# A chunked recurrence ahead of two MLPs: U turned together with V by transposes, V's load moved ahead of L's trip, and 128-column weight blocks

## The chip, the cores and the metric

One core of a Trainium2 chip runs the whole program in one launch. The metric is device time in microseconds (us), from the first to the last instruction and what lies around them; shorter is better. Engines are named as the profile does: PE (TensorE matmul), PEld (its weight loads), DVE (VectorE), ACT (ScalarE), POOL (GpSimd), SP (SyncE, which here issues every DMA).

## The reference, cut to what matters

The change lies in the first of three parts, a recurrence over S = 768 steps for 4 x 8 = 32 heads with D = 40. The other two parts, an MLP with a silu gate and a mixture of 8 experts, take its result y.

```python
state = zeros((B, H, D, D))
for t in range(S):
    y[:, :, t] = einsum('bhd,bhde->bhe', rt, state)
    Sa = einsum('bhde,bhe->bhd', state, at)
    state_decay = state * wt[:, :, None, :] - einsum('bhd,bhe->bhde', Sa, bt)
    state = state_decay + einsum('bhd,bhe->bhde', vt, kt)
```

## The kernel before, in words

The steps are done in NC = 12 chunks of C = 64. Within a chunk the dependence of a step on the ones before it is a triangular system per head. All 32 heads are handled at once, as two halves of 16: one half in partitions 0 to 63, the other in 64 to 127 (vectors along D use 40 of each 64, `lanes`). For chunk n the work is:

- DVE scales a, b, k by running products of w (`scale_a`, `scale_x`).
- L with M: PE forms, per head, the products of b and k with a (`make_lm`, L1354 to L1362), 64 x 64 each, in two parts of 8 heads per half; DVE masks them (`mask_lm`). L holds the system, M the terms that meet V.
- L's trip: SP stores L to DRAM (`put_l`, L416) and reads its 16 x 16 diagonal blocks back with one block to a partition (`get_l`, L427). POOL inverts the blocks step by step (`solve`, L682 to L695) into tt and zz. SP stores them (`put_tz`, L437) and reads them back in two layouts with 14 small DMAs (`get_tz`: t_m L448, z_d L455, z_f L462).
- PE and DVE join the block inverses to the inverse of the whole (`make_m`, `make_t32`, `make_z32`, `make_m2`, `make_z12`).
- `add_mv` and `add_g` form W from M with V and from the state; `make_u` applies the inverse: U. ACT copies U with its sign turned into uv_s beside V (`copy_u`, L801). `make_ut` forms U transposed by 32 more matmuls from W; ACT copies it to uv_t (`copy_ut`, L808), whose other half is V transposed, which SP loads from a second, transposed copy of v in DRAM (`load_vt`, L479).
- `make_ds` takes U and V with b and k to the change of the state; DVE adds and scales it (`next_g`); `turn_g` turns the state by 32 matmuls with an identity.
- u-r-v: PE forms the products of U and V with r (`make_ruv`, L1401 to L1413), in two parts; DVE masks; `make_y` makes y from them and from the turned state; DVE scales (`scale_y`), SP stores y (L496).

Each engine runs its instructions in one written order and waits on semaphores. PE's iteration i does, in this order: W and U of chunk i with L and M of chunk i+2 between, u transposed, ds, the turning of b and k of i+2 (L1372) with u-r-v of i around it, the turning of the state, then the joining of the inverse of chunk i+1 around u-r-v's second part and y of i, and last `add_mv` and `make_z12` of i+1. SP's iteration i (L526 to L552) is: `put_tz(i+1)`, a, `get_tz(i+1)`, `put_l(i+2)`, `get_l(i+2)`, V, x (b and k, L407), V transposed, w (L394), two loads that check w (L385, in the first eight iterations), r (L398), a piece of the MLP's weights (L509), the store of y. So POOL solves chunk i+2 while SP issues what stands behind `get_l`:

```python
                if valid(i + 2):
                    put_l(i + 2)
                    get_l(i + 2)
                if valid(i + 1):
                    load_v(i + 1)
                if i > -3 and valid(i + 3):
                    load_x(i + 3)
                if valid(i + 1):
                    load_vt(i + 1)
                if valid(i + 4):
                    load_w(i + 4)
```

All matmuls of this stage have one line, L1320 (the helper `mm`); they are told apart by their tiles. An fp32 matmul stands in the profile as two PE instructions.

Of the kernel before, what the change touches and what calls it, by code (L numbers as in the profile page):

```python
# [5 lines left out]
F32 = mybir.dt.float32  # L6
# [16 lines left out]
def build_program(nc, r, k, v, w, a, b, r_T, k_T, v_T, w_T, a_T, b_T, v_S, moe_w_gate, moe_w_val,  # L23
                  moe_w_out, moe_rms_g, moe2_w_gate, moe2_w1, moe2_w2, out):

# [134 lines left out]
    g_t = ca("g_t", [LANES, HH * D + PAD], F32)  # L160
    l_in = [ca("l_in0", [P, BLK, BLK], F32), None]
# [4 lines left out]
    ruv = cb("ruv", [P, 2, HH, C], F32)  # L166
    r_t = cb("r_t", [LANES, 2, HH, TC], F32)
    cc = Carve(after_const, small_off)
    m2_s = cc("m2_s", [P, HH, 2 * BLK], F32)
# [3 lines left out]
    uv_s = cc("uv_s", [P, 2 * HH * D + PAD], F32)  # L173
    w_s = cc("w_s", [P, HH * D + PAD], F32)
    g_n = [cc(f"g_n{i}", [LANES, HH, D], F32) for i in range(2)]
# [3 lines left out]
    l_in[1] = cc("l_in1", [P, BLK, BLK], F32)  # L179
# [46 lines left out]
    def by_d(t, half=0):  # L226
        return t[:, HH * D * half:HH * D * (half + 1)].rearrange("p (h d) -> p h d", d=D)

# [4 lines left out]
    with ctx:  # L233
# [44 lines left out]
        in_vt = sem("in_vt")  # L278
# [96 lines left out]
        def _(sp):  # L375
# [64 lines left out]
            def get_tz(n):  # L440
# [16 lines left out]
                wait_pos(sp, pe_ut, n - 1)  # L457
# [7 lines left out]
            def load_v(n):  # L465
                wait_pos(sp, pe_ds, n)
                go()
                for half in range(2):
                    sp.dma_start(by_d(uv_s, half)[64 * (1 - half):64 * (1 - half) + 64],
                                 v_rows[C * n:C * n + C, HH * half:HH * half + HH, :]).then_inc(in_v, 16)  # L470

            def load_vt(n):
                wait_pos(sp, pe_ruv, 2 * n)
                go()
                for half in range(2):
                    hs = slice(HH * half, HH * half + HH)
                    dst = uv_t[lanes(half), :, 1 - half, :].rearrange("p h (c t) -> p c h t", c=2)
                    for c in range(2):
                        sp.dma_start(dst[:, c], v_T[:, 2 * n + c, hs, :]).then_inc(in_vt, 16)  # L479
# [46 lines left out]
            for i in range(-3, NC):  # L526
# [258 lines left out]
        def _(act):  # L785
# [5 lines left out]
            def copy_w(n):  # L791
                act.wait_ge(pe_w, n + 1)
                wait_pos(act, pe_ut, n)
# [10 lines left out]
            def copy_ut(n):  # L804
                act.wait_ge(pe_ut, n + 1)
                wait_pos(act, pe_ruv, 2 * n)
                for half in range(2):
                    last = act.activation(uv_t[lanes(half), :, half, :], p_u[lanes(half), :].rearrange("p (h t) -> p h t", t=C),  # L808
                                          ACT.Copy, scale=-1.0)
                last.then_inc(ut_copied, 1)  # L810
# [8 lines left out]
            def copy_gn(n):  # L819
                act.wait_ge(pe_st, n)  # L820
                wait_pos(act, pe_y, n - 1)
                act.activation(g_n[n % 2][:, :, :], wide(p_w, slice(0, LANES)), ACT.Copy).then_inc(gn_copied, 1)
# [15 lines left out]
            for i in range(-2, NC):  # L838
                if valid(i):
                    copy_w(i)  # L840
                    copy_u(i)
                    copy_ut(i)
# [79 lines left out]
        def _(dve):  # L922
# [8 lines left out]
            for t in (x_raw[:, :, :, :, :], a_raw[:, :, :, :], t_m[:, :, :, :],  # L931
                      z_d[:, :, :, :], z_f[0][:, :, :, :], z_f[1][:, :, :, :], m_s[:, :, :, :], g_t[:, :], uv_s[:, :], w_s[:, :],
                      g_n[0][:, :, :]):
# [54 lines left out]
            def masked(dst, pair, part):  # L988
                hs = slice(HH // 2 * part, HH // 2 * (part + 1))
                return dve.tensor_tensor(dst[:, :, hs, :], pair[:, :].rearrange("p (r h t) -> p r h t", r=2, t=C),  # L990
                                         mask[:, :].unsqueeze(1).unsqueeze(1).broadcast_to([P, 2, HH // 2, C]), ALU.mult)

            def mask_lm(n, part):
# [4 lines left out]
                masked(lm[n % 2], p_lm, part).then_inc(lm_masked, 1)  # L998

            def mask_ruv(n, part):  # L1000
                dve.wait_ge(pe_ruv, 2 * n + part + 1)
                wait_pos(dve, pe_y, n)
                masked(ruv, p_u, part).then_inc(ruv_masked, 1)

            def next_g(n):
                dve.wait_ge(pe_ds, n)
                dve.tensor_tensor(by_d(g_t), p_w[0:LANES, :].rearrange("p (h x) -> p h x", x=C)[:, :, 0:D], by_d(g_t),
                                  ALU.add).then_inc(g_summed, 1)
                dve.wait_ge(g_summed, n)
                dve.tensor_tensor(by_d(g_t), by_d(g_t), whole[n % 4][:, :].unsqueeze(2).broadcast_to([LANES, HH, D]),  # L1010
                                  ALU.mult).then_inc(g_new, 1)
# [13 lines left out]
            def close_z32(n):  # L1025
                dve.wait_ge(pe_z32, n + 1)
                dve.wait_ge(zd_in_done, 64 * (n + 1))
                wait_pos(dve, pe_ut, n - 1)
# [3 lines left out]

            def scale_y(n):
                dve.wait_ge(pe_y, n + 1)
                dve.tensor_tensor(by_head(p_ex[n % 4])[:, :, 0:C], p_u[0:LANES, :].rearrange("p (h t) -> p h t", t=C),
                                  by_head(p_ex[n % 4])[:, :, 0:C], ALU.mult).then_inc(y_scaled, 1)
# [273 lines left out]
        def _(pe):  # L1310
# [17 lines left out]
            def wide_d(t, rows, hh):  # L1328
                return t[rows, D * hh:D * hh + C]
# [8 lines left out]

            def add_g(n):
# [3 lines left out]
                for hh, half in each():  # L1343
                    last = mm(p_w[own(half), at64(hh)], a_t[n % 3][lanes(half), hh, :], wide_d(g_t, lanes(half), hh),
# [3 lines left out]
            def make_lm(n, part):  # L1348
# [360 lines left out]
```

## Time and profile before

| | |
|---|---|
| median of 3 runs | 2455.81 us (2450.3 to 2458.2) |
| the profiled execution's own time | 2458.42 us |
| its span | 2456.7 us, mean granted TensorE clock 0.955 |
| PE / PEld / DVE / ACT / POOL busy | 93% / 85% / 30% / 19% / 18% |
| the recurrence | about 0 to 552 us |
| the MLP and the experts | about 552 to 2457 us |

Busy shares are over the whole span. In the first 9 of the page's 40 slices PE shows 1 to 9 tenths and DMA 4 to 6 tenths; behind them PE is at 9 nearly throughout and DMA at 0 to 2. The parts of the change all lie in those first slices. Instructions on SP are shown as SPq: their time is that of issuing a DMA, and not of the transfer.

### The profile page before, as it was taken

Reading aid. Unit: us, or ns where it says so; the run is one execution under the profiler, and the core shown is the slowest. Engines: PE = TensorE matmul, PEld = TensorE weight load, DVE = VectorE, ACT = ScalarE, POOL = GpSimd, SP = SyncE. Lnnn points to the kernel's source line nnn. Section 1 sums busy time; section 2 is a strip of 40 time slices with the busy share of each in tenths; the row PEclk is TensorE's granted clock in tenths of the full one; section 3 lists DMA queues with packets and bytes.
Section 4 is the critical chain, followed back from the end, with each engine's and each line's share of the span. In section 5 each row is a group of like instructions: output and inputs, shape, how many; then the busy total and the mean of one; then the engine's idle time right before and its main releaser. Section 6 shows DMA issues by size and latency. Waiting matters only on the chain.

```text
span 2456.7 us, 55388 instructions
## 1 busy us (share of the span) xinstructions
PE 2287.0 (93%) x23480; PEld 2083.3 (85%) x23480; DVE 732.5 (30%) x1143; ACT 445.4 (18%) x699; POOL 474.2 (19%) x684
## 2 busy tenths in 40 slices
PE   1888888976999999999999999999999999999999
PEld 1788877875888888889999999999999999999998
DVE  6445544311222222152222222222222222222222
ACT  0111212112222222201111111111111111111111
POOL 2342523204322222333030030020210300300000
PEclk9879998887999999979999999999999999999999
DMA  4565655422000000001010010010000100100000
GB/s 84 102 130 100 129 101 109 88 46 72 19 14 13 0 21 0 21 27 47 0 48 0 0 47 0 6 41 0 28 19 0 43 4 0 38 0 0 11 21 32
DMA packets 240946, 89.80 MB, mean 37 GB/s; under 512 B 205216, under 2 KB 223136, under 8 KB 240800
## 3 DMA queue, kind: packets, MB, share of 16 engines
q1 hardware_dynamic: 240800, 87.61, 15.9%
q8 instruction: 121, 1.98, 0.3%
q14 instruction: 25, 0.20, 0.0%
HBM read 70.27 MB, written 17.30 MB: 36 GB/s over the span
## 4 chain that ended last, share of the span: by engine, by line
PE 70%; issue 13%; SPq 6%; POOL 5%; DMA 4%; DVE 2%; ACT 0%; POOLq 0%; DVEq 0%; ACTq 0%
PE pair L1576 32%; PE pair L1588 29%; PE pair L1320 7%; POOL h_lo L738 3%; DMA l_scratch<-lm 1%; SPq L448 1%; DMA z_scratch<-zz 1%; SPq L427 1%; SPq L455 1%; SPq L462 1%; POOL tt L692 1%; POOL tt_tmp L687 1%; PE pair L1639 1%; DMA uv_s<-in_v_dram 1%; DMA x_raw<-in_b_T_dram 0%
## 5 line engine op out<-in xcount | busy, mean ns | idle before, releaser
L1588 PE MATMUL pair<-e_dn,h_hi 128*128 128x320 f32 x3072 | 681.0, 309 | 4.8 <-DVE h_lo L1237 4.8
L1576 PE MATMUL pair<-x_hi,e_up 128*128 (+1 forms) x1920 | 627.1, 392 | 0.0
L1588 PEld LDWEIGHTS pair<-e_dn,h_hi 128*128 128x128 f32 x3072 | 530.0, 188 | 35.0 <-issue 5.7
L1237 DVE SCALAR_TENSOR_TENSOR h_lo<-pair,h_hi 128x512 fp32r<-128x512 f32 x384 | 265.5, 691 | 961.3 <-ACT h_hi L918 960.8
L1588 PE MATMUL pair<-e_dn,h_lo 128*128 128x320 f32 x1536 | 475.3, 309 | 0.0
L1576 PE MATMUL pair<-x_lo,e_up 128*128 (+1 forms) x1152 | 454.4, 394 | 0.0
L918 ACT ACTIVATE h_hi<-pair 128x512 fp32r<-128x512 f32 x384 | 229.9, 599 | 1147.9 <-PE pair L1576 1147.9
L1576 PEld LDWEIGHTS pair<-x_hi,e_up 128*128 128x128 f32 x1920 | 361.8, 188 | 66.3
L1588 PEld LDWEIGHTS pair<-e_dn,h_lo 128*128 128x128 f32 x1536 | 288.8, 188 | 0.0
L1576 PEld LDWEIGHTS pair<-x_lo,e_up 128*128 128x128 f32 x1152 | 217.0, 188 | 33.6
L657 POOL CAST e_up<-stage 128x512 fp32r<-128x512 f32 x48 | 29.5, 614 | 860.5 <-PE pair L1588 832.6
L738 POOL TENSOR_TENSOR h_lo<-prod,h_hi 128x512 fp32r<-128x512 f32 x72 | 96.2, 1336 | 307.6 <-ACT h_hi L896 307.5
L1588 PE MATMUL pair<-wo_dn,h_hi 128*128 128x320 f32 x576 | 129.5, 312 | 11.8 <-POOL h_lo L738 11.8
L1200 DVE TENSOR_TENSOR prod<-silu,pair 128x512 f32<-128x512 f32 x72 | 49.5, 688 | 277.8 <-PE pair L1576 277.8
L1576 PE MATMUL pair<-x_hi,wg_up 128*128 (+1 forms) x360 | 126.3, 417 | 6.2 <-DVE x_lo L1173 6.2
L1576 PE MATMUL pair<-x_hi,wv_up 128*128 (+1 forms) x360 | 119.3, 396 | 0.0
L1588 PEld LDWEIGHTS pair<-wo_dn,h_hi 128*128 128x128 f32 x576 | 99.7, 190 | 18.9 <-POOL h_lo L738 13.8
L1247 DVE SCALAR_TENSOR_TENSOR acc<-pair,gates,acc 128x320 f32 (+1 forms) x192 | 92.5, 544 | 40.6 <-PE pair L1588 40.5
L1588 PE MATMUL pair<-wo_dn,h_lo 128*128 128x320 f32 x288 | 89.6, 311 | 0.0
L1576 PE MATMUL pair<-x_lo,wg_up 128*128 (+1 forms) x216 | 89.1, 412 | 0.0
L1576 PEld LDWEIGHTS pair<-x_hi,wg_up 128*128 128x128 f32 x360 | 71.8, 199 | 20.3 <-issue 6.4
L1576 PE MATMUL pair<-x_lo,wv_up 128*128 (+1 forms) x216 | 86.3, 400 | 0.0
(153 smaller groups left out, 2146.4 us busy)
## 6 DMA issues: line engine op xcount, KB each, us to landing
stage<-in_moe_w_dram SPq DMA_DIRECT2D x96, 128.0 KB, 2.6
stage<-in_moe_w_dram SPq DMA_DIRECT2D x64, 160.0 KB, 2.9
l_scratch<-lm SPq DMA_DIRECT2D x24, 256.0 KB, 3.9
w_ext<-in_w_T_dram SPq DMA_DIRECT2D x48, 80.0 KB
w_chk<-in_w_dram SPq DMA_DIRECT2D x16, 240.0 KB, 2.8
x_raw<-in_b_T_dram SPq DMA_DIRECT2D x24, 160.0 KB
x_raw<-in_k_T_dram SPq DMA_DIRECT2D x24, 160.0 KB
a_raw<-in_a_T_dram SPq DMA_DIRECT2D x24, 160.0 KB
```

The lines of the kernel that those rows point to most:

```text
L427: sp.dma_start(l_in[n % 2][2 * HH * blk:2 * HH * (blk + 1)], rows[:, at:at + BLK * C].rearrange("q (s t) -> q s t", t=C)[:, :, 0:BLK])\
L448: sp.dma_start(t_m[at:at + BLK, :, slot, :], t_dram[n % 2, blk, half].rearrange("h t s -> t h s"))\
L455: sp.dma_start(z_d[at:at + BLK, :, blk, :], z_dram[n % 2, blk, half].rearrange("h s t -> s h t"))\
L657: pool.tensor_copy(hi, src).then_inc(split_step, 1)
L738: pool.tensor_tensor(h_lo[:, i % 2, :], prod[:, i % 2, :], h_hi[:, i % 2, :].bitcast(F32), ALU.subtract).then_inc(lo_done, 1)
L918: act.activation(h_hi[:, fc % 2, :], h_bank[fc % 4][:, :], ACT.Relu).then_inc(relu_done, 1)
L1200: dve.tensor_tensor(prod[:, i % 2, :], silu[:, i % 2, :], h_bank[2 * par + 1][:, :], ALU.mult).then_inc(pair_free, 1)
L1237: dve.scalar_tensor_tensor(out=h_lo[:, fc % 2, :], in0=h_bank[fc % 4][:, :], scalar=0.0, in1=h_hi[:, fc % 2, :].bitcast(F32), op0=ALU.max, ...
L1247: dve.scalar_tensor_tensor(out=dst, in0=acc_bank[j][:, 0:DM], scalar=gate, in1=dst, op0=ALU.mult, op1=ALU.add).then_inc(acc_added, 1)
L1320: return pe.matmul(dst, lhs, rhs, start=start, stop=stop, skip_group_check=True)
L1576: last = pe.matmul(bank[:, :], weights[:, wt, cols], x[:, xt, at], start=(i == 0), stop=(i == len(parts) - 1))
L1588: last = pe.matmul(acc_bank[j][:, 0:DM], h[:, fc % 2, cols], weights[:, part, fc, :], start=(fc == 0 and i == 0), stop=(fc == chunks - 1 a ...
```

## The change: what it does

- U transposed is no longer a product of its own, and V transposed is no longer loaded. After U has been copied beside V, 16 transposes a chunk turn U and V of two heads at once (128 steps by 104 columns: the even head in lanes 0 to 39, the odd one in 64 to 103), in two parts, the second one in PSUM that M uses. They now stand behind ds. `turn_g` turns two heads at once as well: 8 transposes for 32 matmuls.
- For that, uv_s and g_t hold two heads in 104 columns (`by_two`), r and the turned state are laid out by the parity of the head, ACT copies U in four instructions instead of two, DVE adds and scales the state in four instead of two, and V comes in four DMAs, r in two with runs of 32 values.
- V's load stands ahead of `put_l` and `get_l` in SP's order, and waits for the transposes of the chunk before.
- `make_lm` and `make_ruv` use one weight block of 128 columns where there were two of 64.
- m2_s and one buffer of L's blocks move into space that the MLP's weights fill later.

The diff, without the changed declarations, index helpers and masks:

```diff
             def load_v(n):
                 wait_pos(sp, pe_ds, n)
                 go()
+                wait_pos(sp, pe_ut, 2 * n)
+                go()
                 for half in range(2):
-                    sp.dma_start(by_d(uv_s, half)[64 * (1 - half):64 * (1 - half) + 64],
-                                 v_rows[C * n:C * n + C, HH * half:HH * half + HH, :]).then_inc(in_v, 16)
-            def load_vt(n):
-                wait_pos(sp, pe_ruv, 2 * n)
...
+                    for odd in range(2):
+                        sp.dma_start(by_two(uv_s, half, odd)[64 * (1 - half):64 * (1 - half) + 64],
+                                     v_rows[C * n:C * n + C, HH * half + odd:HH * half + HH:2, :]).then_inc(in_v, 16)
             def load_r(n):
-                load_halves(r_t, r_T, n, in_r)
+                for odd in range(2):
+                    sp.dma_start(r_t[lanes(odd)], r_T[:, 2 * n:2 * n + 2, odd:HEADS:2, :]).then_inc(in_r, 16)
...
                 if valid(i + 1):
                     get_tz(i + 1)
+                if valid(i + 1):
+                    load_v(i + 1)
                 if valid(i + 2):
                     put_l(i + 2)
                     get_l(i + 2)
-                if valid(i + 1):
-                    load_v(i + 1)
                 if i > -3 and valid(i + 3):
                     load_x(i + 3)
-                if valid(i + 1):
-                    load_vt(i + 1)
...
             def copy_u(n):
+                wait_pos(act, pe_ut, 2 * n)
...
-                    last = act.activation(by_d(uv_s, half)[rows], wide(p_w, rows), ACT.Copy, scale=-1.0)
+                    for odd in range(2):
+                        last = act.activation(by_two(uv_s, half, odd)[rows], wide(p_w, rows)[:, odd:HH:2, :], ACT.Copy,
+                                              scale=-1.0)
...
+            def copy_ut(n, part):
+                act.wait_ge(pe_ut, 2 * n + part + 1)
+                wait_pos(act, pe_ruv, 2 * n - 1 + part)
+                js = slice(HH // 4 * part, HH // 4 * (part + 1))
+                act.activation(uv_t[:, :, :, :].rearrange("p (r j) k t -> p r j (k t)", r=2)[:, :, js, :],
+                               (p_u, p_t)[part][0:LANES, :].rearrange("p (r j x) -> p r j x", r=2, x=2 * C), ACT.Copy)\
+                   .then_inc(ut_copied, 1)
...
             def make_lm(n, part):
-                    for slot in (half, 1 - half):
-                        last = mm(p_lm[own(slot), at:at + C], x_bk[lanes(half), hh, slot, :],
-                                  a_t[n % 3][lanes(half), hh, :])
+                    last = mm(p_lm[:, at:at + C], x_bk[lanes(half), hh, :, :].rearrange("p k t -> p (k t)"),
+                              a_t[n % 3][lanes(half), hh, :])
...
+            def make_ut(n, part):
+                if part == 0:
+                    wait_pos(pe, y_scaled, n)
+                else:
+                    pe.wait_ge(m2_copied, n + 1)
+                go()
+                for half in range(2):
+                    for j in range(4 * part, 4 * part + 4):
+                        at = 2 * C * (4 * half + j % 4)
+                        last = pe.transpose((p_u, p_t)[part][0:LANES, at:at + 2 * C],
+                                            two(uv_s, half, j), ident[:, :])
+                last.then_inc(pe_ut, 1)
...
             def make_ruv(n, part):
-                    for slot in (half, 1 - half):
-                        last = mm(p_u[own(slot), at:at + C], uv_t[lanes(half), hh, slot, :], r_t[lanes(half), :, hh, :])
+                    last = mm(p_u[:, at:at + C],
+                              uv_t[lanes(hh % 2), turned(half, hh), :, :].rearrange("p k t -> p (k t)"),
+                              r_t[lanes(hh % 2), :, turned(half, hh), :])
...
             def turn_g(n):
-                for hh, half in each():
-                    last = mm(p_w[lanes(half), at64(hh)], by_d(g_t)[lanes(half), hh, :], ident[lanes(half), own(half)])
+                for j in range(HH // 2):
+                    last = pe.transpose(p_w[0:LANES, 2 * C * j:2 * C * j + LANES], two(g_t, 0, j),
+                                        ident[0:LANES, 0:LANES])
...
             def make_m(n):
+                wait_pos(pe, ut_copied, 2 * n)
...
                 if valid(i):
-                    make_ut(i)
                     make_ds(i)
+                    make_ut(i, 0)
+                    make_ut(i, 1)
```

Waits elsewhere that named the old u transposed (`pe_ut`) as the last reader of W or of the inverse now name `pe_u`.

## Rows read from the trace of the kernel before

**Rows 1.** Busy time by engine, 40 to 500 us; then granted clock, DMA share, GB/s.
```profile
40.00:500.00 460.00, 381.44 (x11947) 364.64 (x11949) 208.63 (x242) 88.12 (x121) 167.24 (x403) 0.89 0.55 108
```
**Rows 2.** Waits of SP's queue, 0 to 520 us: total us, times, longest.
```profile
SPq L385 <- DVE w_ext L942: 18.0, 13, 3.4
SPq L379 <- POOL zz L695: 15.6, 5, 5.7
...
SPq L379 <- PE pair L1320: 2.8, 1, 2.8
```
**Rows 3.** Waits of PE, 0 to 552 us.
```profile
PE pair L1320 <- DMA uv_s<-in_v_dram: 19.9, 7, 4.5
```
**Rows 4.** Timeline of SP (start us, us, issue), chunk 2's store of t, then chunk 9.
```profile
137.75 0.92 SPq L437 DMA_DIRECT2D t_scratch<-tt  x1
...
383.48 0.35 SPq L437 DMA_DIRECT2D t_scratch<-tt  x1
...
395.54 1.34 SPq L416 DMA_DIRECT2D l_scratch<-lm  x2
400.96 2.99 SPq L427 DMA_DIRECT2D l_in<-l_scratch  x4
...
407.39 5.60 SPq L479 DMA_DIRECT2D uv_t<-in_v_T_dram  x4
...
421.74 0.92 SPq L437 DMA_DIRECT2D t_scratch<-tt  x1
...
426.28 3.72 SPq L448 DMA_DIRECT2D t_m<-t_scratch  x6
...
435.11 2.35 SPq L416 DMA_DIRECT2D l_scratch<-lm  x2
```
**Rows 5.** Timeline of POOL: the solve's last copy (chunk 2), first and last (chunk 9).
```profile
134.70 0.60 POOL L695 COPY zz<-tt 128x256 f32<-128x256 f32 x1
...
405.56 0.40 POOL L682 COPY tt<-tt_eye 128x256 f32<-128x256 f32 x1 [19.32 <-DMA l_in<-l_scratch]
418.55 0.62 POOL L695 COPY zz<-tt 128x256 f32<-128x256 f32 x1
```
**Rows 6.** Four DMA lines: issue ns min/median/max, first and last; V's landing.
```profile
L427 SPq DMA_DIRECT2D l_in<-l_scratch x48: 308/489/1921, 43.5 to 482.2; - x48
...
L469 SPq DMA_DIRECT2D uv_s<-in_v_dram x24: 624/672/1901, 80.4 to 510.9; - x24
...
DMA to landing us min/median/max: 3.2/3.9/5.7
...
L479 SPq DMA_DIRECT2D uv_t<-in_v_T_dram x48: 282/642/4381, 83.7 to 514.0; - x48
...
L398 SPq DMA_DIRECT2D r_t<-in_r_T_dram x24: 282/346/1736, 95.3 to 517.8; - x24
```
**Rows 7.** Timeline of PE and ACT: one ds (chunk 8), then the last chunk.
```profile
425.97 1.99 PE L1320 MATMUL pair<-uv_s,bk_s 128*40 128x64 f32 x64
...
506.07 1.99 PE L1320 MATMUL pair<-t_m,lm 64*64 64x64 f32 x61
...
529.87 1.41 ACT L801 ACTIVATE uv_s<-pair 64x640 f32<-64x640 f32 x2 [3.45 <-PE pair L1320]
532.04 2.05 ACT L808 ACTIVATE uv_t<-pair 40x1024 f32<-40x1024 f32 x2 [0.76 <-PE pair L1320]
```
**Rows 8.** Groups of PE instructions by form, 40 to 500 us: busy us, mean ns; idle before.
```profile
L1320 PE MATMUL pair<-a_t,x_bk 40*64 40x64 f32 x1408 | 33.0, 248 | 19.1 <-DVE x_bk L984 12.5 <-DVE lm L990 5.5 <-issue 0.9
...
L1320 PE MATMUL pair<-r_t,uv_t 40*64 40x64 f32 x1280 | 27.8, 231 | 2.6 <-issue 2.6
...
L1320 PE MATMUL pair<-ident,g_t 40*40 40x64 f32 x640 | 23.5, 233 | 1.8 <-issue 1.1 <-DVE g_t L1010 0.7
...
L1320 PE MATMUL pair<-z_f,w_s 64*40 64x64 f32 x699 | 22.3, 216 | 4.8 <-issue 4.8
...
L1372 PE MATMUL pair<-ident,x_bk 40*128 40x40 f32 x368 | 17.1, 242 | 5.4 <-ACT bk_s L816 3.1 <-DVE lm L990 1.4 <-issue 0.8
```

More of the change, by code:

```diff
@@ L172, in build_program @@
     resets = cc("resets", [LANES, HH * C1], F32)
-    uv_s = cc("uv_s", [P, 2 * HH * D + PAD], F32)
+    uv_s = cc("uv_s", [P, HH * LANES + PAD], F32)
     w_s = cc("w_s", [P, HH * D + PAD], F32)
-    g_n = [cc(f"g_n{i}", [LANES, HH, D], F32) for i in range(2)]
+    g_n = [cc(f"g_n{i}", [LANES, 2, HH // 2, D], F32) for i in range(2)]
     mask = cc("mask", [P, C], F32)
@@ L227, in by_d, with by_two @@
         return t[:, HH * D * half:HH * D * (half + 1)].rearrange("p (h d) -> p h d", d=D)
+    def by_two(t, half, odd):
+        at = HH // 2 * LANES * half
+        return t[:, at:at + HH // 2 * LANES].rearrange("p (j x) -> p j x", x=LANES)[:, :, C * odd:C * odd + D]
     def lanes(half, n=D):
@@ L277, in build_program @@
         in_v = sem("in_v")
-        in_vt = sem("in_vt")
         in_r = sem("in_r")
@@ L1002, in mask_ruv @@
                 wait_pos(dve, pe_y, n)
-                masked(ruv, p_u, part).then_inc(ruv_masked, 1)
+                masked(ruv[:, part, :, :, :], p_u).then_inc(ruv_masked, 1)
             def next_g(n):
                 dve.wait_ge(pe_ds, n)
-                dve.tensor_tensor(by_d(g_t), p_w[0:LANES, :].rearrange("p (h x) -> p h x", x=C)[:, :, 0:D], by_d(g_t),
-                                  ALU.add).then_inc(g_summed, 1)
+                for odd in range(2):
+                    last = dve.tensor_tensor(by_two(g_t, 0, odd), p_w[0:LANES, :].rearrange("p (h x) -> p h x", x=C)
+                                             [:, odd:HH:2, 0:D], by_two(g_t, 0, odd), ALU.add)
+                last.then_inc(g_summed, 1)
                 dve.wait_ge(g_summed, n)
-                dve.tensor_tensor(by_d(g_t), by_d(g_t), whole[n % 4][:, :].unsqueeze(2).broadcast_to([LANES, HH, D]),
-                                  ALU.mult).then_inc(g_new, 1)
+                for odd in range(2):
+                    last = dve.tensor_tensor(by_two(g_t, 0, odd), by_two(g_t, 0, odd),
+                                             whole[n % 4][:, odd:HH:2].unsqueeze(2).broadcast_to([LANES, HH // 2, D]),
+                                             ALU.mult)
+                last.then_inc(g_new, 1)
             def mask_m(n):
@@ L1326, in other, with wide_d, two, turned @@
                 return slice(64 * (1 - half), 64 * (1 - half) + 64)
-            def wide_d(t, rows, hh):
-                return t[rows, D * hh:D * hh + C]
+            def wide_d(t, rows, half, hh):
+                at = HH // 2 * LANES * half + LANES * (hh // 2) + C * (hh % 2)
+                return t[rows, at:at + C]
+            def two(t, half, j):
+                at = HH // 2 * LANES * half + LANES * j
+                return t[:, at:at + LANES]
+            def turned(half, hh):
+                return HH // 2 * half + hh // 2
+            def by_odd(hh):
+                at = 512 * (hh % 2) + C * (hh // 2)
+                return slice(at, at + C)
             def at64(hh):
@@ L1337, in each, with by_parity @@
                         yield hh, half
+            def by_parity(first, last):
+                for even in range(first, last, 2):
+                    for half in range(2):
+                        for hh in (even, even + 1):
+                            yield hh, half
             def add_g(n):
@@ L1343, in add_g @@
                 for hh, half in each():
-                    last = mm(p_w[own(half), at64(hh)], a_t[n % 3][lanes(half), hh, :], wide_d(g_t, lanes(half), hh),
+                    last = mm(p_w[own(half), at64(hh)], a_t[n % 3][lanes(half), hh, :], wide_d(g_t, lanes(half), 0, hh),
                               start=False)
@@ L1397, in make_ds @@
                     last = mm(p_w[lanes(half), at64(hh)], bk_s[n % 3][:, half, hh, :],
-                              wide_d(uv_s, slice(0, P), HH * half + hh))
+                              wide_d(uv_s, slice(0, P), half, hh))
                 last.then_inc(pe_ds, 1)
@@ L1473, in make_y @@
                 for hh, half in each():
-                    mm(p_u[lanes(half), at64(hh)], bk_s[n % 3][:, half, hh, :], ruv[:, half, hh, :],
-                       start=(hh % 8 == 0), stop=False)
+                    mm(p_u[lanes(half), by_odd(hh)], bk_s[n % 3][:, half, hh, :],
+                       ruv[:, hh // 8, hh % 2, 4 * half + hh % 8 // 2, :], start=(hh < 2), stop=False)
                 for hh, half in each():
-                    last = mm(p_u[lanes(half), at64(hh)], g_n[n % 2][lanes(half), hh, :], r_t[lanes(half), :, hh, :],
-                              start=False)
+                    last = mm(p_u[lanes(half), by_odd(hh)], g_n[n % 2][lanes(hh % 2), half, hh // 2, :],
+                              r_t[lanes(hh % 2), :, turned(half, hh), :], start=False)
                 last.then_inc(pe_y, 1)
             def add_mv(n):
-                pe.wait_ge(in_v, 32 * (n + 1))
+                pe.wait_ge(in_v, 64 * (n + 1))
                 wait_pos(pe, gn_copied, n)
@@ L1486, in add_mv @@
                     last = mm(p_w[own(half), at64(hh)], lm[n % 2][other(half), half, hh, :],
-                              wide_d(uv_s, other(half), HH * half + hh), start=(hh % 8 == 0), stop=False)
+                              wide_d(uv_s, other(half), half, hh), start=(hh % 8 == 0), stop=False)
                 last.then_inc(pe_mv, 1)
```

65 lines of the change are left out of this document (26 added, 39 removed).

## The prediction

> **What bounds the kernel now.** I read the page first. Its busy shares name TensorE, 93% of the span, but that is a mean over two stages: the change touches the first 550 us (the recurrence, 12 chunks of 64 steps), not the matmul stage behind it. Over 40 to 500 us PE is busy 381 of 460 us at a mean granted clock of 0.89 [rows 1]: 79 us are left over. So the question is who waits for whom. SP, which issues every DMA in one order, waits there for POOL's solution of the 16-blocks (zz, 15.6 us, five times), for DVE's check loop (18.0 us) and for its own trips through DRAM; its one wait for PE is 2.8 us [rows 2]. PE does wait for SP: 19.9 us for V's rows [rows 3]. PE follows; SP together with POOL sets the pace.
>
> That pace can be laid out as a ring. From one store of L to the next [rows 4, 5]: store to the read of L 5.4 us (395.54 to 400.96), to POOL's start 4.6 (405.56), the solve 13.6 (to 418.55 + 0.62 = 419.17), SP not yet there 2.6 (421.74), t and z to DRAM 4.5 (426.28), their 14 loads and the next store's waits 8.8 (435.11). The sum is 39.6 us with nothing left over, and no step is PE's. What SP issues after the read of L (V, x, V transposed, w, r, a piece of weights, y) lies beside the solve and ends 2.6 us after it. Those 2.6 are all that SP can give back there.
>
> **The change part by part.**
>
> *V ahead of L's trip.* V's load leaves the stretch that the solve covers and enters the ring, between the last load of z and L's store. It is four DMAs in place of two, each of 64 x 8 runs of 160 bytes. A DMA of l_in has as many runs (32 x 16) and a median of 0.49 us; one of V's old ones, with twice as many, 0.67 [rows 6]. So 4 x 0.49, gaps of 0.04 between and two waits of 0.1 make 2.3 us less a shorter first issue, 2.1, and I add 0.4 for SP's occasional long issues (maxima near 1.9 us in the same rows): 2.5 us, bounds 2.1 and 3.0 (four at 0.67 and the rest as before). V(n) comes ahead of the store of L(n+1) for n = 0 to 10: 11 x 2.5 = +27.5 us (23 to 33). Its two waits (the last chunk's state update, and the new transposes, done) are over long before: ds ends at 427.96, L's store comes at 435.11 [rows 4, 7]. Were the transposes to be 7 us later than ds, all that is behind V on SP's queue would wait, L first.
>
> *V's packets ahead of L's.* V lands 3.9 us after its issue [rows 6], and L's first issue comes some 2.3 us behind V's first. Served strictly in turn, L would land 1.6 us later; served as issued, not at all. I take 0.2 per chunk: +2 (0 to 18).
>
> *V transposed, from DRAM, removed.* Four DMAs, 5.6 us at 407.39, the largest block of SP's order [rows 4]; median 0.64, maximum 4.4 us [rows 6]: one of the four stalls behind x's large transfer. That stall does not go: w's four issues now stand behind x, and I expect 2.5 us of it there. SP saves about 3 us, and 1.3 of V's two, and then waits for POOL. So what comes back is no more than SP's lateness at t's store, 2.57 us in chunk 9 (421.74 against 419.17), 2.45 in chunk 2 (137.75 against 134.70 + 0.60) and the like in six chunks [rows 4, 5]; in the others the solve is last already. Where the check loads run (four of the six) their wait for DVE stays, and I give 1.4 each; 2.4 in the other two and 0.6 in one more: 4 x 1.4 + 2 x 2.4 + 0.6 = 11 us back (7 to 16). Where SP waits at t's store, its issue is short (0.35 at 383.48 against 0.92 at 421.74) [rows 4]: -2 (0 to -4.5).
>
> *r with heads of one parity.* Runs of 128 bytes in place of 2 KB. V transposed had such runs and took 1.4 us an issue at 407.39; r's median is 0.35 [rows 4, 6]. r lies beside the solve, its cover is what the removed block leaves. Cost 0; if that cover is gone, 1 us in each of the six chunks (0 to 6).
>
> *TensorE, ACT, DVE.* L with M, and u-r-v, issue half the instructions (33.0 us over 11 chunks, 27.8 over 10: 3.0 and 2.8 a chunk), u transposed (22.3/11 = 2.0) and the old turning of g (23.5/10 = 2.35) go, 24 transposes come [rows 8]. No row shows transposes of 128 columns in a stream; turning b and k (40 columns) took 17.1 us for 368, so 24 cost between 1.1 us and, by columns, 3.2 times that, 3.6. A block of 128 weight columns may take half of the two that it replaces or as long as both. PE saves 0.75 to 6.2 us a chunk; I take 3.5, near the middle. In the ring it is worth 0: PE's next late thing is t_m, for which it then waits ahead of making M. ACT copies u in four instructions for two and DVE updates the state in four for two, a few tenths each, beside the ring as well.
>
> *Ends.* Head: larger zero fills against a shorter first L with M, 0 (-1 to +1). Tail: from M of the last chunk at 506.07 on, PE, ACT and DVE take turns. The halves of u-r-v get shorter there; but u's copy (1.41 us) lay beside u transposed, and now u is turned after ds, so that the copies of it (2.05 us) stand alone as before and the turning in front of them too [rows 7]. PE also comes to this stretch out of a wait, and in the stage the granted clock was at the lower of its two levels (1.2 GHz against 2.4) for part of the time [rows 1]. +1 (-2 to +6).
>
> Sum: 27.5 + 2 - 11 - 2 + 0 + 1 = +17.5 us. The profiled execution took 2458.4 us, 2.6 above the median of the runs; the same term on the median gives 2455.8 + 17.5 = 2473 us.
>
> **The rivals.**
>
> *PE sets the pace* (faster). For: PE is the fullest engine, 83% over 40 to 500 us [rows 1], and V is what it waited for. Then V's 19.9 us [rows 3] and 3.5 x 11 come back: 2455.8 - 58 = 2398 us. Against: SP, whose DMAs feed every chunk, waits for PE in none of them [rows 2]. Chance 0.14. The Trainium skill, "Perfetto Trace Analysis", section "Identifying the Most-Contended Engine", would have the engine of highest occupancy improved first, TensorE judged by its weight loads; by it this rival is the forecast. Weight loads are busy 365 of the 460 us [rows 1]: the trace agrees on which engine is fullest and says nothing by that on who waits.
>
> *The effects cancel* (no change). V's four issues cost 2.1 us, all of SP's lateness comes back in the six chunks and t's store is short in all: 23 - 15.5 - 4.5 + 1 = +4, 2460 us. For: the solve is last in five chunks already, so SP's section is near its length. Against: the check's wait. Chance 0.21.
>
> *The DMA queues choke* (slower still). L waits for V's packets (+18 in place of +2), and r behind w holds SP beyond the solve (+6, and only 7 of the 11 come back): 2473 + 16 + 6 + 4 = 2499 us. It decides from the point at which SP reaches t's store after zz in most chunks. For: V transposed stalled up to 4.4 us. Against: only 1.6 us of V can ever be ahead of L. Chance 0.07. The Trainium skill, "DMA: Bandwidth & Descriptors", section "Why small descriptors are slow (HBM only)", gives each descriptor a fixed overhead whatever its size; by it r's change is a loss in the queues. No row of before shows r in short runs.
>
> **How the numbers follow.** Forecast 0.58, PE 0.14, cancel 0.21, choke 0.07. A measurement of this kernel tells about 0.3%, 7.4 us, from no change. Slower: forecast and choke, 0.64, their edges given and taken; within: 0.21; faster: 0.15, nearly all PE's. The bounds of the terms add to -0.5 and +57 us; they won't all fall on one side. PE's time is left out, and the outer part of choke: 2452 to 2492.
>
> **What would show it.** Right: SP waits for zz in eight or more chunks; between the last load of z and L's store stand four issues of V; one w issue has a stall of about 3 us; PE waits no more for uv_s but for t_m, 4 us or more a chunk; PE's busy time in the stage falls by 8 to 68 us with nothing to show for it; the mean ring grows by 1 to 2 us. Wrong: a shorter ring, SP waiting for PE's new transposes, or L landing over 7 us after its store. If the ring shortens while SP waits for zz, the cost of V in it is the term that failed.

## The result, and the profile after

| | before | after |
|---|---|---|
| median | 2455.71 us (2450.3 to 2458.2, 4 runs) | 2470.04 us (2467.23 to 2473.13, 4 runs) |
| span of the profiled execution | 2456.7 us | 2465.5 us |

The ratio is 1.0059, 95% interval 1.0031 to 1.0087: 14 us slower, forecast 2473. A second set of runs of the same kernel gave 2469.79 and 1.0068 (1.0041 to 1.0095).

The windows of the kernel after, 40 to 500 us, in the columns of [rows 1]:

```profile
40.00:500.00 460.00, 397.60 (x9347) 379.42 (x9346) 217.65 (x263) 83.90 (x136) 159.20 (x384) 0.87 0.52 98
```

PE issues 2600 instructions fewer than in [rows 1] and is busy 16 us longer (5 us longer, 386.84, in a second profile of the same kernel). I had expected 8 to 68 us less. The groups by form say where:

```profile
L1329 PE MATMUL pair<-a_t,x_bk 40*128 40x64 f32 x723 | 67.6, 360 | 39.2 <-DVE x_bk L986 37.8 <-DVE lm L991 1.4
L1329 PE MATMUL pair<-r_t,uv_t 40*128 40x64 f32 x640 | 41.5, 282 | 0.0
...
L1420 PE MATMUL pair<-ident,uv_s 128*104 128x128 f32 x160 | 21.0, 288 | 0.0
...
L1452 PE MATMUL pair<-ident,g_t 104*104 104x104 f32 x80 | 9.5, 264 | 0.0
```

Against [rows 8], L with M went from 33.0 to 67.6 us and u-r-v from 27.8 to 41.5, with half the instructions. The 24 transposes a chunk (the last two lines) take 30.5 us over ten chunks, about 3 a chunk, inside the 1.1 to 3.6 of the prediction: the blocks cost the time, not the transposes. Next SP's waits, 0 to 530 us, for [rows 2]:

```profile
SPq L389 <- DVE w_ext L944: 35.3, 14, 4.7
SPq L383 <- POOL zz L692: 28.1, 8, 7.1
...
SPq L383 <- PE pair L1329: 8.6, 2, 6.7
...
SPq L383 <- PE pair L1420: 1.4, 1, 1.4
```

SP waits for the solve in eight chunks, as forecast, but its wait for DVE's check of w has doubled (18.0 to 35.3 us). Of its waits for PE the long one (6.7 us) lies behind 500 us, after the last ring, as did the one of 2.8 us in [rows 2]. PE's waits, 0 to 562 us, for [rows 3]:

```profile
PE pair L1329 <- DVE x_bk L986: 70.9, 9, 33.2
PE pair L1329 <- DMA t_m<-t_scratch: 10.9, 5, 3.6
```

The 19.9 us for V's rows are gone from the list. In their place stands x_bk (33.2 of it the head's start; 44.1 in three waits before): PE is early and waits for the scaled b and k of two chunks on.

Chunk 9 on SP (start, us, issue), for [rows 4]:

```profile
407.56 2.76 SPq L466 DMA_DIRECT2D z_f<-z_scratch  x4
410.50 2.66 SPq L476 DMA_DIRECT2D uv_s<-in_v_dram  x4
413.67 1.31 SPq L420 DMA_DIRECT2D l_scratch<-lm  x2
418.37 2.56 SPq L431 DMA_DIRECT2D l_in<-l_scratch  x4
...
422.68 5.33 SPq L398 DMA_DIRECT2D w_ext<-in_w_T_dram  x4
428.12 2.66 SPq L483 DMA_DIRECT2D r_t<-in_r_T_dram  x2
...
436.08 0.35 SPq L441 DMA_DIRECT2D t_scratch<-tt  x1
```

V stands between z and L's store. V transposed is gone, w has its stall (5.33 us for 3.43 before), r takes 2.66 for 0.85, and t's store waits for the solve. The groups of V's and r's issues (ns min/median/max):

```profile
L476 SPq DMA_DIRECT2D uv_s<-in_v_dram x48: 624/635/1596, 76.8 to 519.4; - x48
...
DMA to landing us min/median/max: 2.5/2.6/3.8
...
L483 SPq DMA_DIRECT2D r_t<-in_r_T_dram x24: 282/816/5081, 100.7 to 527.2; - x24
```

**The ring, term by term.** The steps of [rows 4, 5], summed over the eleven rings from the first store of L to the twelfth, in the profile of before and two of after:

| us over eleven rings | before | after | after again | expected change | measured |
|---|---|---|---|---|---|
| last load of z to L's store (V) | 2.0 | 39.0 | 36.6 | +27.5 | +37.0, +34.6 |
| L's store to its read | 58.2 | 59.3 | 57.7 | +2 | +1.1, -0.5 |
| read to POOL's start | 48.9 | 49.4 | 49.6 | 0 | +0.5, +0.7 |
| solve | 172.2 | 168.4 | 171.2 | 0 | -3.8, -1.0 |
| SP late at t's store | 16.6 | 12.0 | 13.1 | -11 | -4.6, -3.5 |
| t's store to the loads of t | 41.0 | 32.1 | 35.9 | -2 | -8.9, -5.1 |
| the 14 loads | 96.0 | 83.6 | 86.7 | 0 | -12.4, -9.3 |
| sum | 435.0 | 443.8 | 450.7 | +16.5 | +8.8, +15.7 |
| last store of L to the last loads of t | 27.4 | 22.6 | 23.3 | none given | -4.8, -4.1 |
| head: start to the first store of L | 38.8 | 43.4 | 42.7 | 0 | +4.6, +3.9 |
| tail: last loads of t to the last y | 45.9 | 48.7 | 48.9 | +1 | +2.8, +3.0 |

The stage behind, which the change leaves alone, took 1909.7, 1907.1 and 1904.7 us; with the sum of the rings and the last three rows it makes up the span. One profile's ring sum differs from the next by 7 us for the same kernel, so a single term is good to a few us.

### The profile page after: what moved, and what is told of

It reads as the page before. It is cut to its first block, busy times and chain, and to the rows that moved or that the text cites. A ratio compares the mean times of both kernels' runs of the same rounds, so it can differ in the third digit from the quotient of the medians.

```text
span 2465.5 us, 49989 instructions
## 1 busy us (share of the span) xinstructions
PE 2311.5 (94%) x20752; PEld 2106.1 (85%) x20752; DVE 740.1 (30%) x1165; ACT 444.3 (18%) x723; POOL 471.7 (19%) x684
## 4 chain that ended last, share of the span: by engine, by line
PE 70%; issue 13%; SPq 6%; POOL 5%; DMA 5%; DVE 2%; ACT 0%; POOLq 0%; DVEq 0%
PE pair L1613 32%; PE pair L1625 29%; PE pair L1329 7%; POOL h_lo L735 3%; DMA l_scratch<-lm 1%; DMA x_raw<-in_b_T_dram 1%; SPq L452 1%; SPq L476 1%; DMA z_scratch<-zz 1%; SPq L431 1%; POOL tt L689 1%; POOL tt_tmp L684 1%; SPq L466 1%; DVE x_bk L986 1%; PE pair L1676 1%
## 5 line engine op out<-in xcount | busy, mean ns | idle before, releaser
L1613 PE MATMUL pair<-x_lo,e_up 128*128 (+1 forms) x1152 | 454.6, 395 | 0.0
L1329 PE MATMUL pair<-a_t,x_bk 40*128 40x64 f32 x768 | 72.6, 363 | 73.8 <-DVE x_bk L986 70.9
L1625 PE MATMUL pair<-wo_dn,h_hi 128*128 128x320 f32 x576 | 129.4, 312 | 11.4 <-POOL h_lo L735 11.4
L1329 PEld LDWEIGHTS pair<-a_t,x_bk 40*128 40x128 f32 x768 | 68.8, 272 | 76.1 <-issue 75.0
L1256 DVE SCALAR_TENSOR_TENSOR acc<-pair,gates,acc 128x320 f32 (+1 forms) x192 | 92.6, 544 | 39.9 <-PE pair L1625 39.9
```

What stands on the lines that cost most here:

```text
L1256: dve.scalar_tensor_tensor(out=dst, in0=acc_bank[j][:, 0:DM], scalar=gate, in1=dst, op0=ALU.mult, op1=ALU.add).then_inc(acc_added, 1)
L1329: return pe.matmul(dst, lhs, rhs, start=start, stop=stop, skip_group_check=True)
L1613: last = pe.matmul(bank[:, :], weights[:, wt, cols], x[:, xt, at], start=(i == 0), stop=(i == len(parts) - 1))
L1625: last = pe.matmul(acc_bank[j][:, 0:DM], h[:, fc % 2, cols], weights[:, part, fc, :], start=(fc == 0 and i == 0), stop=(fc == chunks - 1 a ...
```

## The experiments

Theory: SP's one order and POOL's solve set the ring, V's four issues lengthen it, PE's time in the ring is free. Main rival: TensorE's 128-column blocks cost the time. A third suspect came with the profile: r's short runs and the check of w take what V transposed gave back. Ratios are to the kernel before, run beside the experiments (medians 2457.38 us beside the first four, 2456.65 beside the next four, 2455.22 beside the last three), each with its 95% interval.

### V behind L's trip again

```diff
-                if valid(i + 1):
-                    load_v(i + 1)
                 if valid(i + 2):
                     put_l(i + 2)
                     get_l(i + 2)
+                if valid(i + 1):
+                    load_v(i + 1)
```

> The changed kernel with V's load put back behind the read of L, nothing else. Ring theory (SP and POOL set the pace, V in the ring costs 3.4 us a chunk, 37 us in all; some 17 us of it comes back as lateness of SP at t's store and some as longer issues): about 2455 us (2448 to 2463), faster than the changed kernel by 7 to 22 us; SP's wait for zz falls under 15 us. Rival (PE sets the pace, and its 128-column blocks made it slower): the order of SP's loads does not matter, 2470 us.

2460.25 us (12 runs), 1.0002 (0.998 to 1.0024) of before: V's place is worth about 10 us of the 14, and the rest does not part from zero. But SP is 28.9 us late over the rings (12.0 with V ahead), and V transposed, gone, brings nothing. Something else holds SP.

### Two 64-column blocks again

```diff
-                    last = mm(p_lm[:, at:at + C], x_bk[lanes(half), hh, :, :].rearrange("p k t -> p (k t)"),
-                              a_t[n % 3][lanes(half), hh, :])
+                    for slot in (half, 1 - half):
+                        last = mm(p_lm[own(slot), at:at + C], x_bk[lanes(half), hh, slot, :],
+                                  a_t[n % 3][lanes(half), hh, :])
```

and the like in `make_ruv`.

> The changed kernel with two 64-column weight blocks again for L with M and for u-r-v, nothing else. Ring theory: PE gets some 3.4 us a chunk shorter, which is worth something only at the ends (about 3.4 us in the first L with M, 1.7 in the last u-r-v) and in the few waits of SP for PE (3): 2462 us (2458 to 2466). Rival (PE sets the pace): 12 x 3.4 = 41 us come back, 2430 us.

2461.65 us (12 runs), 1.002 (1.0001 to 1.0039), 8 us less than after. Its windows, 40 to 500 us:

```profile
40.00:500.00 460.00, 347.84 (x10610) 330.41 (x10610) 216.29 (x262) 83.37 (x135) 162.61 (x371) 0.87 0.51 97
```

PE's busy time falls by 50 us at the same granted clock, and 8 us of that reach the end: the rival's 2430 is refuted. The ring did not shorten (454.6 us in its profile); the head did, by 3.4 (39.98 against 43.37), and the tail by 3.3 (45.4 against 48.7). PE now waits for t_m in eleven chunks, 4.2 us each:

```profile
PE pair L1329 <- DMA t_m<-t_scratch: 45.9, 11, 6.7
```

### Both together

> Both: V's load behind the read of L and 64-column blocks, with the transposes and r by parity kept. Ring theory: the two parts add, 2447 us (2438 to 2456), faster than either of the two kernels. Rival (PE sets the pace): as with 64-column blocks alone, 2430 us. If the two parts don't add, V's place mattered only because PE was slow.

2455.95 us (12 runs), 1.0006 (0.9987 to 1.0025). A miss by 9 us: the time of before comes back, and no more. SP was late by 33.0 us over the rings, more than the 16.6 of before, whose V transposed this kernel doesn't even load.

### The kernel before with only V's load ahead of L's trip

```diff
+                if valid(i + 1):
+                    load_v(i + 1)
                 if valid(i + 2):
                     put_l(i + 2)
                     get_l(i + 2)
-                if valid(i + 1):
-                    load_v(i + 1)
```

> The kernel before with nothing changed but V's load (its two DMAs) put ahead of L's store. Ring theory: 11 x 1.9 us enter the ring, 1.5 us of SP's lateness comes back in six chunks: 2467 us (2461 to 2473), and PE's 19.9 us of waits for V are gone all the same. Rival (V late for PE is what costs time): those 19.9 us come back, 2436 us.

2457.13 us (12 runs), 0.9994 (0.9974 to 1.0013): no change, a miss for the ring's sum. V's two issues put 17.0 us in and L's landing 6.4; SP's lateness gave back 10.7, the stores of t and z 4.1, the solve 4.1 and POOL's start 2.9, while the 14 loads took 2.1 more: +3.7 in all. The rival fared worse. PE's waits, 0 to 552 us:

```profile
PE pair L1320 <- DVE x_bk L984: 70.0, 11, 32.5
...
PE pair L1320 <- DMA t_m<-t_scratch: 15.5, 7, 4.7
```

V's 19.9 us are gone from it and nothing is faster: PE waits for x_bk and t_m instead.

### The change once more, beside the next three

> The changed kernel itself once more, beside the next three on one chip, so that their differences of a few us are read against it. Ring theory, with V's place, r's short runs and the check's wait each holding SP: 2470 us (2465 to 2475). Rival (its first four runs lay high by chance, and all variants are one time): 2462 us.

2469.79 us (8 runs), 1.0068 (1.0041 to 1.0095).

### r in long runs

```diff
-                    sp.dma_start(r_t[lanes(odd)], r_T[:, 2 * n:2 * n + 2, odd:HEADS:2, :]).then_inc(in_r, 16)
+                    sp.dma_start(r_t[lanes(odd)], r_T[:, 2 * n:2 * n + 2, HH * odd:HH * odd + HH, :]).then_inc(in_r, 16)
```

with the heads of r put in that order where its transposed copy is made.

> The changed kernel with r's transposed copy laid out by parity of the head, so that r's two DMAs have runs of 2 KB again; nothing else. Ring theory: SP's time on r falls from 29 to about 12 us over the recurrence; it lies beside the solve and is worth its length only in the four chunks where SP is late: 6 us less than the changed kernel, 2464 us. Rival (what SP does beside the solve is hidden everywhere): no change.

2463.74 us (12 runs), 1.0025 (1.0005 to 1.0046): 6 us less than after, as I gave. Its interval overlaps those of after (which begin at 1.0031 and 1.0041), so the size is rough. The group of r's issues:

```profile
L483 SPq DMA_DIRECT2D r_t<-in_r_T_dram x24: 283/346/1561, 100.1 to 533.5; - x24
```

Median 0.346 us in place of 0.816. Up to 540 us SP spends 11.0 us on r in place of 29.0, and its lateness over the rings is 5.2 us in place of 12.0 and 13.1. The prediction had costed r's short runs at 0, bound 6. The Trainium skill, "DMA: Bandwidth & Descriptors", section "Why small descriptors are slow (HBM only)", has a fixed cost for every descriptor whatever its size, so that r's change loses; the run agrees in direction, with about 6 us. It shows the loss where SP issues; when r's packets land is in no trace here.

### The check of w loaded one chunk later

```diff
-                if -3 <= i and 2 * (i + 4) + 1 < NCHK:
-                    load_check(2 * (i + 4))
-                    load_check(2 * (i + 4) + 1)
+                if -2 <= i and 2 * (i + 3) + 1 < NCHK:
+                    load_check(2 * (i + 3))
+                    load_check(2 * (i + 3) + 1)
```

> The changed kernel with each pair of check loads issued one iteration later, at the same place of SP's order, so that DVE's check of the pair before is long done; nothing else. Ring theory: SP's wait for the check falls from 35 to under 20 us, its lateness in chunks 2 to 5 from 10.9 to about 1 us: 8 us less than the changed kernel, 2462 us. Rival (SP then waits at y's store for DVE's scaling of y, behind the same x): 2 us less.

2451.71 us (12 runs), 0.9989 (0.997 to 1.0008): 18 us less than after, more than the 8 I gave it. Chunk 3 shows how. SP before:

```profile
156.57 2.11 SPq L427 DMA_DIRECT2D l_in<-l_scratch  x4
...
162.74 6.49 SPq L479 DMA_DIRECT2D uv_t<-in_v_T_dram  x4
...
172.64 1.69 SPq L385 DMA_DIRECT2D w_chk<-in_w_dram  x2
174.44 0.69 SPq L398 DMA_DIRECT2D r_t<-in_r_T_dram  x2
...
178.88 1.12 SPq L437 DMA_DIRECT2D t_scratch<-tt  x1
```

SP after:

```profile
167.62 1.91 SPq L431 DMA_DIRECT2D l_in<-l_scratch  x4
...
171.90 5.93 SPq L398 DMA_DIRECT2D w_ext<-in_w_T_dram  x4
182.50 1.71 SPq L389 DMA_DIRECT2D w_chk<-in_w_dram  x2
184.33 2.14 SPq L483 DMA_DIRECT2D r_t<-in_r_T_dram  x2
...
190.56 0.35 SPq L441 DMA_DIRECT2D t_scratch<-tt  x1
```

DVE after, what the check load waits for:

```profile
177.50 2.57 DVE L986 TENSOR_TENSOR x_bk<-x_raw,q_ex 104x1024 f32<-104x1024 f32 x2 [13.33 <-DMA x_raw<-in_b_T_dram]
...
181.12 0.64 DVE L944 CUSTOM_DVE_ANT_0 w_chk<-w_chk 128x480 f32<-128x480 f32 x1
```

With V and V transposed gone from this stretch (1.34 + 6.49 us), SP was done with w at 177.83. It then waited 4.7 us: the check load wants the space of a check that DVE does only behind x_bk, and x_bk waits for x's load to land. So from the read of L to the check loads it is 14.9 us (182.50 - 167.62) where it was 16.1 (172.64 - 156.57): 1.2 us saved of 7.8. Then r and the weights take 2.1 us more, and t's store comes 22.9 us behind the read of L (22.3 before). With the check a chunk later:

```profile
161.33 2.96 SPq L431 DMA_DIRECT2D l_in<-l_scratch  x4
...
171.76 2.18 SPq L389 DMA_DIRECT2D w_chk<-in_w_dram  x2
...
180.99 0.35 SPq L441 DMA_DIRECT2D t_scratch<-tt  x1
```

10.4 us to the check loads, and t's store follows the solve, whose last copy on POOL is this:

```profile
180.23 0.60 POOL L692 COPY zz<-tt 128x256 f32<-128x256 f32 x1
```

SP's waits over 0 to 530 us have no check left, and the solve in all twelve chunks:

```profile
SPq L383 <- POOL zz L692: 45.5, 12, 7.8
```

(Columns here: waited for, us in total, times, longest.) Over the rings SP's lateness falls from 13.1 us (after again) to 1.8, the solve from 171.2 to 163.5, the stores of t and z from 35.9 to 29.1. I had foreseen the first alone.

### All four edits

> The transposes kept, and four things altered: V's load behind the read of L, 64-column blocks for L with M and u-r-v, r in runs of 2 KB, check loads one iteration later. Ring theory: the ring loses V's 37 us and SP's section behind the read of L (about 19 us) fits beside the solve, so that lateness is under 10 us: the 11 rings take 400 to 415 us against 435 of the kernel before, and the time is 2430 us (2422 to 2445), faster than both kernels. Rival (what SP has to issue is conserved, every block removed comes back as a stall of the next): 2450 us.

2432.64 us (6 runs), 0.9898 (0.9872 to 0.9923): faster than both kernels, 37 us below the change. The single edits add to 9.8 + 8.4 + 6.1 + 18.1 = 42 us. The time came as forecast, the ring did not: in the profile its sum is 423.0 us, with SP 13.1 late, outside my 400 to 415. That profile is 20.6 us shorter than the one of before; 12.0 of it lie in the rings and 10.3 in the stage behind, which the edits leave alone.

### The kernel before with the check one chunk later

The check's edit of above, alone on the kernel before.

> The kernel before with the loads of w for the check one chunk later, nothing else. Theory (SP's place at the store of t and the solve's length set the ring): SP's lateness over the eleven rings falls from 16.6 to about 8 us, since V transposed still stalls behind x, and the solve gets some 5 us shorter over all, since DVE's check no longer runs beside it: about 2445 us (2438 to 2452). Rival (the check matters only where V's load has moved the ring): no change, 2456 us.

2449.73 us (12 runs), 0.9972 (0.9955 to 0.999): 5.5 us less than before, inside what I gave. Not by the way I gave: in its profile the solve is 13.1 us shorter over the rings, and SP's lateness grew from 16.6 to 23.0, with V transposed at the 61.2 us of issue time that it had; the ring's sum fell by 3.7 (435.0 to 431.3). That execution, 2441.68 us, was the fastest of the twelve, and 13.3 us of its lead over the profile of before lie in the stage behind. The four edits on the change (2432.64) beat this kernel by 17 us. So what is left of the change there (U turned with V instead of loading V transposed and multiplying U once more, and the state turned two heads at a time) is a gain; its parts were not tried one by one.

### All four, but V ahead of L's trip

> The version with all four edits (2432.6 us), but with V's load ahead of L's trip again: V's place alone, where neither the check nor r's short runs hold SP. Theory: V's four issues add 36 us to the rings; SP's lateness (13 us) goes nearly whole, and the stores of t and z and the 14 loads get some 15 us shorter because SP has waited ahead of them: +8 to +12, about 2443 us (2436 to 2450). Rival (nothing is left to give back once the check is out of the way): the whole price, 2465 to 2469 us.

2451.4 us (12 runs), 0.998 (0.9964 to 0.9997): 19 us more than with V behind: a miss, just above my range and well below the rival's 2465 to 2469. SP's wait for the solve with V ahead, 0 to 530 us:

```profile
SPq L383 <- POOL zz L692: 54.7, 12, 11.3
```

and with V behind:

```profile
SPq L383 <- POOL zz L692: 24.4, 5, 8.3
```

The four issues put 38.2 us into the rings (41.2 against 3.0); lateness gives back 11.4, the stores 7.8, the loads 7.1. PE's waits with V behind:

```profile
PE pair L1329 <- DMA uv_s<-in_v_dram: 25.3, 10, 5.3
```

The fastest of these kernels is the one in which PE waits most for V (25.1 us in "Both together", 19.9 before).

### All four, but 128-column blocks

> The version with all four edits (2432.6 us), but with one weight block of 128 columns for L with M and for u-r-v again: the blocks alone. Theory: a block of 128 columns takes as long as both of 64 that ran side by side; at the head and the tail of the stage that stands alone, and where SP does not wait for PE it costs nothing: +5 to +9, about 2440 us (2436 to 2444). Rival (PE is not what anything waits for): 2433 us, no difference. PE's busy time over 40 to 500 us rises by 25 to 35 us by the theory and stays within 10 us of that by the rival.

2435.62 us (7 runs), 0.992 (0.9889 to 0.9952). The 3 us over the 64-column version don't part from zero, the two intervals overlap: inconclusive between 2433 and 2440. PE over 40 to 500 us with 128 columns:

```profile
40.00:500.00 460.00, 405.77 (x10052) 386.34 (x10052) 219.86 (x273) 90.00 (x146) 166.03 (x403) 0.91 0.51 102
```

and with 64:

```profile
40.00:500.00 460.00, 379.55 (x11134) 359.53 (x11138) 214.15 (x268) 89.91 (x146) 156.08 (x403) 0.86 0.51 102
```

26 us more of PE, at a higher granted clock (0.91 against 0.86), for at most a few at the end. The ring's sum in the two profiles is 407.7 us with 128 columns and 423.0 with 64: a longer PE did not lengthen it. The head (43.0 against 39.9), the tail (53.1 against 49.6) and the stage behind (1907.1 against 1899.3) were longer.

## Why the prediction was right, and where its terms were wrong

**The pace.** That SP and POOL set it and PE follows held in each experiment that parts the two: 50 us of PE busy time moved the end by 8, 26 us by 3 (not resolved), and PE's wait for V was largest in the fastest kernel. The rival from "Perfetto Trace Analysis" in the Trainium skill, section "Identifying the Most-Contended Engine", improving the fullest engine, fails in this stage: weight loads too fell by 49 us (379.42 to 330.41) for those 8. Direction and time came out as forecast: 14 us for 17.5. The ring grew by 8.8 and 15.7 us for the expected 16.5, but V, SP's lateness and t's store all lie outside their own bounds, and the 14 loads and the head, put at 0, moved by 9 to 12 and by 4 us. The errors have both signs and made up for each other, so that the number is this close is in part luck. Of the signs named ahead, PE's busy time did not fall, and PE's wait for t_m fell short (10.9 us in five waits, not 4 a chunk). With 64-column blocks it is the 4.2 a chunk of the run above: the time that I had PE wait for t_m went into the longer blocks. SP's wait for the new transposes was one of 1.4 us, and no read of L stood more than 6.4 us behind its store.

**V in the ring** (27.5 expected, bounds 23 and 33; 37.0 and 34.6). I priced each of four issues by l_in's 0.49 us, as it has as many runs. Measured: 0.635, hardly less than the 0.672 of the old issue with twice the runs [rows 6]; the price did not fall with the count. In chunk 9 the four take 2.66 us, with waits and gaps ahead of L's store 3.35 (410.32, where z's loads end, to 413.67).

**What V ahead costs in the end.** Ring terms give part of it back, so neither 37 nor 27.5 is its price: 10 us in the change (V behind again), nothing that shows on the kernel before, 19 where neither r nor the check holds SP.

**SP's lateness** (-11 expected; -4.6 and -3.5). The failing size was "1.4 each" in the chunks with check loads. There SP became later, not earlier: 3.40, 2.93 and 3.36 us in chunks 2 to 4 against 2.44, 2.57 and 2.71 (in chunk 5 it fell from 2.20 to 1.19, but rose to 3.20 in the second profile). In the other late chunks the lateness went whole, as expected. The wait for the check is tied to x's landing, not to SP's place, and grew as SP came earlier. The run with the check a chunk later shows it: 13.1 to 1.8.

**Issues behind a wait** (t's store -2 expected). The stores fell by 8.9 and 5.1 us and the 14 loads, which I had left as they were, by 12.4 and 9.3. The rows of chunk 9 are 0.35 us for t's store in place of 0.92, and 2.77 + 1.85 + 2.76 for the 14 loads ahead of V. For t's store the reading of the prediction holds over all thirteen profiles: its issue has a median of 0.35 us in the 80 rings where SP had waited for POOL and 0.88 in the 63 where it came late. The loads do not follow that: they took 95.4 to 98.1 us on the kernel before and its two variants, also with SP late by only 5.9 us, and 83.6 to 92.4 on the change and its variants, also with SP late by 33.0. What makes them shorter on the change stays open.

**r's short runs** (0 expected, up to 6): about 6 us, the bound, by the run with long runs.

**V transposed's stall** moved to w, as forecast. Issue time on SP, summed to 540 us: V transposed 61.2 to 0; w 35.6 to 58.2, r 11.9 to 29.0, V 17.6 to 33.4, the MLP's weights 9.8 to 16.6. V's part is the price of its four issues. In the run with long runs r falls to 11.0, the weights to 10.0, and w stays at 55.8: what r gave up did not move on to another load. So of the 61.2 us only w's 22.6 can be called a stall in a new place, and all of SP's issues together fell from 361.7 to 338.3.

**TensorE** (3.5 us a chunk saved, expected; worth 0). The sign was wrong, the worth in the ring right. The size that failed is the block of 128 columns, which I let take at most as long as the two that it replaces: half the instructions took more time, not less. For u-r-v's first part in the last chunk the row of before is 1.16 us for 64 instructions (534.23), that of after 2.00 for 32 (543.41). The Trainium skill, "TensorEngine Tiling (Array Packing)", section "Tiling Modes", lists four independent tiles of 64x64 against two of 64x128; by that rule a block of 128 saves nothing. The trace agrees and goes further: it loses, by the factor 1.7. Where PE's time is not covered, it counted: the head, first of before,

```profile
31.64 1.98 PE L1320 MATMUL pair<-a_t,x_bk 40*64 40x64 f32 x64 [31.64 <-DVE x_bk L984]
35.34 1.98 PE L1320 MATMUL pair<-a_t,x_bk 40*64 40x64 f32 x64 [1.71 <-DVE lm L990]
```

and then of after:

```profile
33.18 3.68 PE L1329 MATMUL pair<-a_t,x_bk 40*128 40x64 f32 x32 [33.18 <-DVE x_bk L986]
38.27 3.68 PE L1329 MATMUL pair<-a_t,x_bk 40*128 40x64 f32 x32 [1.41 <-DVE lm L991]
```

Two parts, 1.7 us more each, both alone on the path: 3.4 of the head's 4.6, where I had 0 (-1 to +1) on the strength of a "shorter" first L with M. The first part also starts 1.5 us later; why was not tried. Both rows are longer than those of the last chunk for as many instructions (1.98 against 1.16, 3.68 against 2.00), though the granted clock reads 1.00 in both stretches; that stays open too.

**Still open.** The profiled pair differs by 8.8 us and the medians by 14.3; the second profile of after is 13.6 above that of before (2472.04 against 2458.42), so much of the gap is spread between executions. How far the shorter solve comes from DVE's check no longer running beside it was not tried by itself. Of the solve's 180 products (L687) 11 ran mostly beside the check in before and 2 with the check later on that kernel, which goes the same way as its 13.1 us but, at 0.58 us for 0.27 and with a subtraction beside each product, makes some 6 of them (an estimate). On the change it is 10, and 17 with the check later, where the solve got shorter as well. So the check is not all of it.

## What to carry to other kernels

When an engine issues in one order, look up behind each removed issue which wait comes next in that order and what that wait is tied to: time given back to a queue that stands ahead of a fixed wait is not given back. A load put ahead of a store on the ring lengthens the ring by its issues, however long the reader had waited for it; how much of that reaches the end (0, 10 and 19 us here) depends on what else the queue was late for. A sum that comes out right does not make its terms right. And an edit that helps in one place and costs in three others is worth taking apart: what was left of the change gained 17 us once V, the blocks, r and the check were put right.

## What the runs showed of the hardware

- The issue of a DMA with 512 runs of 160 bytes took 0.635 us, with 1024 runs 0.672: nearly the same. Splitting V's loads in two nearly doubled their price on SP (17.6 to 33.4 us).
- POOL is slowed beside some operations of DVE. On after, an operation of the solve on 128x64 beside DVE's x_bk:

```profile
308.25 1.16 POOL L684 TENSOR_TENSOR tt_tmp<-l_in,tt 128x64 f32<-128x64 f32 x1
```

In the version with all four edits the same operation, in another phase against DVE:

```profile
320.96 0.29 POOL L684 TENSOR_TENSOR tt_tmp<-l_in,tt 128x64 f32<-128x64 f32 x1
```

Four times as long. DVE's x_bk stands at 307.97 for 2.51 us in the first:

```profile
307.97 2.51 DVE L986 TENSOR_TENSOR x_bk<-x_raw,q_ex 104x1024 f32<-104x1024 f32 x2 [9.76 <-DMA x_raw<-in_b_T_dram]
```

Not every operation of DVE does this. Later in the same solve, POOL beside DVE's masking of L (`lm`, out of PSUM):

```profile
314.54 0.28 POOL L684 TENSOR_TENSOR tt_tmp<-l_in,tt 128x55 f32<-128x55 f32 x1
```

```profile
314.21 1.22 DVE L991 TENSOR_TENSOR lm<-pair,mask 128x1024 f32<-128x1024 f32 x1
```

Over the twelve solves of after, the median of these products is 1.16 us beside x_bk (13 of them), 0.58 beside the check (10), 0.27 beside lm (22) and 0.27 with DVE idle (121). So the length of the solve depends on what DVE does beside it, which the ring of the prediction took as fixed.
